# Batch 1's attention two pairs at a time, with masked copies, in every second gap of the dense groups; a shorter path from batch 0's passes to its transform

### Which function is being tuned?

```python
# attention: 2 batches x 8 heads, 768 steps, head size 48, state 48 x 48
for t in range(S):
    y[t] = r[t] @ (state + outer(u * k[t], v[t]))
    state = w[t][:, None] * state + outer(k[t], v[t])
# second layer: x is (2, 768, 384)
u = x + real(fft(fft(x, axis=tokens), axis=channels))
x = u + relu(layernorm(u) @ w_ch1) @ w_ch2          # 384 -> 1536 -> 384
# third layer: gated MLP with a 768 x 768 product over tokens
h = gelu(x @ w_in); a, v = halves(h)
x = x + (a * (w_sg @ (layernorm(v) * g) + b_sg)) @ w_out
```

### Which lines change?

- Pairs 4 to 7 also run two at a time (4 with 5, 6 with 7). From level 1 on ACT makes masked copies of the right blocks, over all 128 rows, with a per-row scale of 1 or 0 from two new columns of UCOL; they go into UR and UK, which are free after level 0. The scores of levels 1 to 5 are then products over 128 rows in PSUM bank 0 or 1, and POOL's update of R waits for ACT's copies instead of for TensorE.
- The plan lays a level of both pairs into about every second gap. Level 0 of pairs 4 and 5 comes after token groups 2 and 4, level 1 and 2 in the channel transform, levels 3 to 5 and all tails in the dense groups. `within` is one unit, the state chain is two units instead of three.
- POOL's order: batch 0's weight pieces 0 to 2 come first, and pair 4 starts after batch 0's XL; then levels of both pairs alternate, with low pieces between.
- SP: UCOL first; pieces 4 to 11 all before the waits for pairs 6 and 7.
- Start: the bonus constant has its own semaphore, a first dummy activation (WARM) is put ahead of ACT's work, and DVE scales the keys of pairs 0 and 1.
- Batch 0's last passes: scores of pair 4 are gone from between them, `within(3)` is ahead of the chunk states, DVE copies KT[3], and the folds of batch 0 start once three of the four token sums are there.

```diff
-        plan = {("tokens", 0): [("score", 4, 3)],
-                ("tokens", 1): [("score", 4, 4)],
...
-                ("channels", 5): [("across", 4)],
-                ("channels", 6): [("score", 5, 0)]}
+        plan = {("tokens", 2): [("first", 4)],
+                ("tokens", 4): [("first", 5)],
+                ("channels", 1): [("level", 4, 1)],
+                ("channels", 5): [("level", 4, 2)]}
...
+            return [[("kt", q)] + more, [("kv", q), ("chain", q, 1, 5)], [("chain", q, 6, 10)], [("within", q)], [("across", q)]]
+        units = [[("level", 4, 3)], [], [("level", 4, 4)], [], [("level", 4, 5)]] + tail(4, []) + tail(5, [])
+        units += [[("prepare", 6)], [("first", 6)], [], [], [("prepare", 7)], [("first", 7)]]
+        for lev in range(1, NLEV):
+            units += [[], [("level", 6, lev)]] if lev < 4 else [[("level", 6, lev)]]
+        units += [[]] + tail(6, []) + tail(7, [("fold", 4, 7, 0), ("fold", 4, 7, 1)])
+        units += [[("fold", 7, 8, 0), ("fold", 7, 8, 1)]]
...
+            sp.dma_start(UCOL[:, :], ucol).then_inc(s_bonus, 16)
             load_kw(0)
...
-            for n in range(4, 8):
+            for n in range(4, first_pieces):
                 load_piece(n)
...
+            for q in range(6, NPAIR):
+                sp.wait_ge(s_y, q - 1)
+                load_kw(q)
+                load_r(q)
+                load_v(q)
...
-                    if q < LANES:
-                        pool.wait_ge(s_rm, copied(q, lev))
-                    else:
-                        pool.wait_ge(s_scores, step(q, lev))
+                    pool.wait_ge(s_rm, copied(q, lev))
...
+            for n in range(3):
+                low_piece(n)
             pool.wait_ge(s_y, 3)
             pool.dma_start(W2H[:, :], w2).then_inc(s_cast1, 16)
+            pool.wait_ge(s_xl, NC // 2)
+            for q in range(4, 6):
+                decays(q, 0)
+            for q in range(4, 6):
+                level(q, 0)
+            for n in range(3, 6):
+                low_piece(n)
+            for q in range(4, 6):
+                level(q, 1)
             first_deviation(0)
             low_piece(6)
+            for q in range(4, 6):
+                level(q, 2)
             low_piece(7)
+            for lev in range(3, NLEV):
+                for q in range(4, 6):
+                    level(q, lev)
+                if lev == 3:
+                    first_deviation(1)
+                low_piece(5 + lev)
+            low_piece(first_pieces - 1)
...
+            act.wait_ge(s_warm, 1)
+            act.activation(WARM[:, :], WARM[:, :], ACT.Copy, scale=1.0)
...
+                    to = right_queries(q, lev)[rows, :, a, :].rearrange("p c (m l) -> p c m l", l=length)
+                    if q < LANES:
+                        act.copy(to, queries).then_inc(s_rm, 1)
+                    else:
+                        act.activation(to, queries, ACT.Copy, scale=UCOL[:, HP + a:HP + a + 1]).then_inc(s_rm, 1)
...
+            def prepare_keys(q):
+                dve.wait_ge(s_kw[q], 16)
+                if q == 0:
+                    dve.wait_ge(s_bonus, 16)
+                keys = KW[q][:, 0, :]
+                dve.tensor_scalar(by_parity(UK[q][:, :], 0), by_parity(keys, 0), 1.0, None, ALU.mult).then_inc(s_uk_dve, 1)
+                dve.tensor_scalar(by_parity(UK[q][:, :], 1), by_parity(keys, 1), UCOL[:, q:q + 1], None, ALU.mult).then_inc(s_uk_dve, 1)
...
-            keep(4, 0)
+            dve.wait_ge(s_kt, 4)
+            for x in range(2):
+                dve.tensor_scalar(KT[3][:, 3 * x:3 * x + 3, :], tail_bank(3, x)[:, 0:3 * P].rearrange("p (c n) -> p c n", n=P),
+                                  1.0, None, ALU.mult).then_inc(s_ktsb3, 1)
             for part in range(2):
                 token_pairs(0, 2, part)
             for k in range(1, NCH - 1):
                 for q in range(2, 4):
                     next_state(q, k)
-            keep(4, 1)
-            keep(4, 2)
-            for part in range(2):
-                token_pairs(2, 4, part)
+            token_pairs(2, 4, 0)
             fold(0, 0)
+            token_pairs(2, 4, 1)
+            fold_low(0, 0)
             fold(0, 1)
...
-            score(4, 0)
-            within(2, 0)
-            within(2, 1)
+            for q in range(2, 4):
+                within(q, 0)
+                within(q, 1)
             chunk_states(2)
             chunk_states(3)
-            score(4, 1)
-            within(3, 0)
-            within(3, 1)
             across(2)
             across(3)
-            score(4, 2)
```

More of the change, by code:

```diff
@@ L70, in sem @@
             return ctx.enter_context(nc.semaphore(name))
-        def after(engine, s, n):
-            if n > 0:
-                engine.wait_ge(s, n)
         cursor = [0]
@@ L100, in build @@
         VE2 = sb("VE2", [P, NC])
-        UCOL = sb("UCOL", [P, HP])
+        UCOL = sb("UCOL", [P, HP + 2])
+        WARM = sb("WARM", [P, 1])
         MASK = sb("MASK", [P, (1 + MASKED) * (C // 2)])
@@ L326, in build @@
         gaps = [(n, f, part) for n in range(2) for f in range(KF + 2) for part in range(2) if (f < KF if part == 0 else f >= 2)]
         def tail(q, more):
-            return [[("kt", q)] + more, [("kv", q), ("chain", q, 1, 3)], [("chain", q, 4, 7)], [("chain", q, 8, 10)],
-                    [("within", q, 0), ("within", q, 1)], [("across", q)]]
-        levels = [[]] + [[("score", 5, lev)] for lev in range(1, NLEV)] + tail(5, [("prepare", 6)])
-        levels += [[("score", 6, lev)] for lev in range(NLEV)] + tail(6, [("prepare", 7)])
@@ L334, in build @@
-        levels += [[("score", 7, 0)], [("fold", 4, 7, 0)], [("score", 7, 1)], [("fold", 4, 7, 1)]]
-        levels += [[("score", 7, lev)] for lev in range(2, NLEV)] + tail(7, [])
-        levels += [[("fold", 7, 8, 0), ("fold", 7, 8, 1)]]
-        assert len(levels) <= len(gaps) - 7
-        plan |= dict(zip(gaps, levels))
+            return [[("kt", q)] + more, [("kv", q), ("chain", q, 1, 5)], [("chain", q, 6, 10)], [("within", q)], [("across", q)]]
+        units = [[("level", 4, 3)], [], [("level", 4, 4)], [], [("level", 4, 5)]] + tail(4, []) + tail(5, [])
@@ L644, in move @@
                 act.wait_ge(s_picked, picks(q, MASKED - 1))
-                src = right_scores(q, NLEV - 1) if q < LANES else scores(q)[:, :, :, half:C]
+                src = right_scores(q, NLEV - 1)
                 for x in range(2):
@@ L675, in attend @@
                         prepare(q)
-                    if unit == "score" and more[0] == NLEV - 1:
+                    if unit == "first" and q % 2:
+                        right_blocks(q - 1, 1)
+                        right_blocks(q, 1)
+                    if unit == "level" and more[0] < NLEV - 1:
+                        right_blocks(q, more[0] + 1)
+                        right_blocks(q + 1, more[0] + 1)
+                    if unit == "level" and more[0] == NLEV - 1:
                         move(q)
+                        move(q + 1)
                     if unit == "kt":
@@ L761, in _ @@
                 fold_high(0, g)
-            attend(("tokens", 0))
+            prepare(5)
             transform_high(0)
-            for part in (0, 1, 2, 4, 5):
-                attend(("channels", part))
+            attend(("channels", 1))
             for n in range(CHUNKS):
@@ L771, in _ @@
                         high_u(n, t)
+                    if n == 0:
+                        attend(("channels", 5))
                 relu_chunk(n)
@@ L888, in attend @@
                 for unit, q, *more in plan.get(gap, ()):
-                    if unit == "score":
+                    if unit == "first":
+                        keep(q, 0)
+                    if unit == "level":
                         keep(q, more[0])
+                        keep(q + 1, more[0])
                     if unit == "chain":
@@ L965, in spectrum @@
                 if b == 0:
-                    for part in range(3):
-                        attend(("channels", part))
+                    attend(("channels", 1))
                 add_u(b, 0)
@@ L1269, in attend @@
                 for unit, q, *more in plan.get(gap, ()):
-                    if unit == "score":
+                    if unit == "first":
+                        score(q, 0)
+                    if unit == "level":
                         score(q, more[0])
+                        score(q + 1, more[0])
                     if unit == "kt":
```

176 lines of the change are left out of this document (79 added, 97 removed).

### Where does the old version spend its time?

How to read it: one execution, slowest core, us unless ns; L and a number is a source line. 1 busy time by engine, 2 the same in 40 slices (tenths; PEclk the granted TensorE clock), 3 DMA queues, 4 the chain that set the end, 5 groups by cost and what they waited for, 6 DMA issues and landing times.

```text
span 482.1 us, 11350 instructions
## 1 busy us (share of the span) xinstructions
PE 417.8 (87%) x4832; PEld 396.7 (82%) x4832; DVE 259.4 (54%) x511; ACT 145.8 (30%) x299; POOL 160.0 (33%) x174
## 2 busy tenths in 40 slices
PE   0667657389799669999999899999999999999997
PEld 0556656378689558999999799999989999989997
DVE  2668756756854223563344715321269775389572
ACT  0786540232114004212122111121145522257120
POOL 1887651373253064132140206750001601007000
PEclk9978878799899959999999999999999999999999
DMA  8914081921400500000000394520000000100002
GB/s 293 390 34 177 2 319 46 350 59 44 173 19 3 189 1 3 2 3 2 1 1 1 112 376 104 160 66 1 0 3 0 1 1 33 67 0 2 0 2 98
DMA packets 10418, 37.87 MB, mean 79 GB/s; under 512 B 1408, under 2 KB 3200, under 8 KB 9600
## 3 DMA queue, kind: packets, MB, share of 16 engines
q1 hardware_dynamic: 9360, 24.16, 14.8%
q0 software_dynamic: 1008, 12.99, 7.0%
HBM read 34.78 MB, written 2.36 MB: 77 GB/s over the span
## 4 chain that ended last, share of the span: by engine, by line
PE 65%; issue 17%; POOL 8%; DVE 5%; ACT 3%; DMA 1%; SPq 1%; POOLq 0%; DVEq 0%; ACTq 0%
PE PS L1164 18%; PE PS L1166 17%; PE PS L1165 17%; PE PS L1201 4%; POOL R L476 3%; PE PS L1244 2%; POOL WP L458 1%; DMA IDENT<-ident_dram 1%; DVE ST L874 1%; POOL W2L L492 1%; PE PS L1255 1%; PE PS L1223 1%; PE PS L1339 1%; PE PS L1346 1%; PE PS L1193 1%
## 5 line engine op out<-in xcount | busy, mean ns | idle before, releaser
L997 DVE SCALAR_TENSOR_TENSOR HL<-PS,HH 128x384 fp32r<-128x384 f32 x48 | 26.8, 558 | 85.4 <-ACT HH L717 85.3
L476 POOL TENSOR_TENSOR R<-R,WP 128x384 f32<-128x384 f32 x40 | 43.2, 1080 | 66.7 <-PE PS L1201 60.1
L717 ACT ACTIVATE HH<-PS 128x384 fp32r<-128x384 f32 x48 | 23.6, 492 | 125.8 <-PE PS L1166 125.8
L836 DVE TENSOR_TENSOR KW<-KW,WP 128x384 f32<-128x384 f32 x40 | 31.9, 800 | 41.0 <-PE PS L1201 29.5
L1164 PE MATMUL PS<-UTH,W1H 128*128 128x384 f32 x144 | 51.6, 358 | 1.3 <-DVE UTL L959 1.3
L1164 PE MATMUL PS<-W2H,HH 128*128 128x384 f32 x144 | 50.2, 349 | 0.0
L1165 PE MATMUL PS<-UTL,W1H 128*128 128x384 f32 x144 | 49.5, 344 | 0.0
L1166 PE MATMUL PS<-UTH,W1L 128*128 128x384 f32 x144 | 49.5, 344 | 0.0
L1166 PE MATMUL PS<-W2H,HL 128*128 128x384 f32 x144 | 48.6, 337 | 0.0
L1165 PE MATMUL PS<-W2L,HH 128*128 128x384 f32 x144 | 48.6, 337 | 0.0
L1166 PE MATMUL PS<-SGH,ZL 128*128 128x384 f32 x96 | 32.1, 334 | 0.0
(11 more groups left out here) (132 smaller groups left out, 1035.5 us busy)
## 6 DMA issues: line engine op xcount, KB each, us to landing
KW<-kw_dram SPq DMA_DIRECT2D x8, 768.0 KB, 6.0
RAW<-w_dram SPq DMA_DIRECT2D x12, 384.0 KB, 7.1
R<-r_dram SPq DMA_DIRECT2D x8, 384.0 KB, 6.4
V<-v_dram SPq DMA_DIRECT2D x8, 288.0 KB, 7.4
W1H<-w_dram POOLq DMA_DIRECT2D x1, 2304.0 KB, 9.7
W2H<-w_dram POOLq DMA_DIRECT2D x1, 2304.0 KB, 9.6
SGH<-w_sgt_dram POOLq DMA_DIRECT2D x1, 2304.0 KB, 11.8
RAW<-w_sgt_dram SPq DMA_DIRECT2D x6, 384.0 KB, 3.2
```

The source lines that it names most:

```text
L476: pool.tensor_tensor(right, right, left_decay.broadcast_to([P, S // length // 2, length]), ALU.mult).then_inc(s_upr, 1)
L717: act.activation(HH[:, f % HSLOT, :], hidden_bank(n, f), ACT.Relu).then_inc(s_hh, 1)
L836: dve.tensor_tensor(left, left, right_decay.broadcast_to([P, S // length // 2, length]), ALU.mult).then_inc(s_upk, 1)
L997: dve.scalar_tensor_tensor(HL[:, f % HSLOT, :], hidden_bank(n, f), 0.0, HH[:, f % HSLOT, :].bitcast(F32), ALU.max, ALU.subtract).then_inc( ...
```

### What were the times without the change?

| | us |
|---|---|
| median of 3 runs (lowest, highest) | 488.76 (483.39, 492.10) |
| profiled execution, its own time | 483.93 |
| its span | 482.1 |
| PE busy | 417.8 (87%) |
| DVE busy | 259.4 (54%) |
| POOL busy | 160.0 (33%) |
| ACT busy | 145.8 (30%) |

### What happened to the run time?

The edit saved 3.2% of the run time.

The changed kernel takes 469.88 us (median of 4 runs, 467.97 to 472.61) against 486.52 (median of 4, 483.39 to 492.10, run on the same chip), a ratio of 0.968 with the 95% interval 0.958 to 0.978. A ratio is taken without the slowest executions of a kernel, a median is taken over all, so the two need not agree to the last digit (469.88 over 486.52 is 0.966). The forecast of 466 was 3.9 us too low and the range, 454 to 479, held it. The profiled execution is the slowest of the four, 472.61 with a span of 470.8. So on the forecast's own basis, one profiled execution against the other, 22.4 us were expected and the span gave 11.3 (482.1 to 470.8).

The account below looks back on a forecast made before the run. TensorE was taken as full from about 240 us, the time to be had in the first 180 us. Terms -3.7 - 6.9 - 5.6 - 12.1 + 3.9 + 2 = -22.4 took 483.93 to 461.5, as a median 466; range 454 to 479.

Parts of the forecast that it names:

- Start: Before attention's first work: POOL's first update of R at 10.7 instead of 14.44 us, -3.7 (bounds -2.5 and -4.5).
- Passes to the transform: Batch 0's attention to its transform: first transform product at 86.0 instead of 92.87, -6.9 us (bounds -4 and -8).
- Transform to first MLP product: Batch 0's transform to the first MLP group: 31.0 us instead of 36.6, -5.6 (bounds -9 and +1).
- Dense groups: MLP groups: -12.1 us for the idle hole, +3.9 for pair 4's tail and scores, +2 for two-pair levels.
- the hole: TensorE idle at 163.8 to 173.2 us, POOL waiting for late weight pieces: 9.4 idle plus 2.7 half clock, -12.1.
- B: Rival: POOL bounds the two-pair levels, 5.0 against 4.8 us, R lengthened to 1.4; 10 us lost, 476; chance 0.20.
- C: Rival: slower, ACT's right blocks wait for POOL's second R and hold the next HH; 34 us, 500; chance 0.05.
- E: Rival: short path eaten by KW5's landing, `prepare(5)` holding AH, and pieces late again; 484; chance 0.05.
- The rule on tiles: Batch 1's scores: by parallel tiles alone, half as many padded records save nothing; rows read as a tenth saved.

Follow-up runs that it names:

- prep5_later: The changed kernel with ACT's `prepare(5)` moved from ahead of batch 0's high halves to the gap behind token group 2: 467.26 us, ratio 0.966.
- un_alone: The changed kernel with `prepare(5)` moved behind token group 2 and POOL kept idle while DVE normalises the first three tiles: 465.70 us, ratio 0.962.
- sp_back: The changed kernel with weight pieces 10 and 11 issued behind the loads of pair 7 again: 470.83 us, ratio 0.966 to the kernel before.
- start_sp: The kernel before with only the changed start and weight pieces 10 and 11 issued ahead of pair 7's wait: 470.08 us, ratio 0.971.
- best: The changed kernel with `prepare(5)` later, POOL idle during the UN, second normalising at f = 8, tile 5's channel product ahead of the first transpose: 462.59 us, ratio 0.957.
- norm_later: The changed kernel with the second normalising of the next half batch at f = 8 instead of f = 6: 466.05 us, ratio 0.965.
- after: The profiled execution of the changed kernel itself, without further edits: 472.61 us, the slowest of four with median 469.88.
- low67_early: The changed kernel with POOL's low pieces 6 and 7 ahead of the first deviation and of level 2 of pairs 4 and 5: 470.10 us, ratio 0.972.
- low_later: The changed kernel with POOL's low pieces 3 to 5 behind level 1 of pairs 4 and 5 instead of ahead: 467.95 us, ratio 0.960.
- sp_only: The kernel before with only SP's order changed, weight pieces 10 and 11 ahead of the wait for pair 7: 474.29 us, ratio 0.968.
- start_only: The kernel before with only the changed start (UCOL first, WARM, keys of pairs 0 and 1 scaled on DVE): 481.56 us, ratio 0.986.

### Why was the prediction right, and where it was not?

- **Start**, -3.7. R came 4.15 us earlier. `across(1)` ended at 59.89, only 1.6 earlier, in the profiled execution, but in the twelve profiles with the new start it ended between 53.4 and 59.9, on average at 56.7, against 61.5 and 61.3 with the old one. So about -4.7 on average. That is of the forecast's size, within a scatter of 6.5 us; the profiled execution was the latest of the twelve.
- **Passes to the transform**, -6.9. Measured -7.5. The transposes start 4.85 us behind the end of `across(1)` instead of 6.4 (1.6 forecast, 1.6 found).
- **Transform to first MLP product**, -5.6. Measured +1.7. This is the step that failed: "the scores of level 1 start at 101.7 without a stall, 0.7 us of margin", and "`prepare(5)` (2.2 us) stands on ACT before AH: 0.3 us". Those scores started 19.7 us behind the transform's start (103.52), not 15.7. The landing itself was forecast well (9.6 us after the issue, measured 10.1); what hangs on it was not: AH waited for `prepare(5)`, AL and then pair 4's keys and pick on DVE waited for AH, and score (5, 0) for the pick. That is worth 2.3 us (prep5_later), not 0.3. The delay of UN by POOL was in the forecast as one instruction each, but not as idle time of TensorE, and costs 0.9 more (un_alone); nor was the lower clock behind it, 2.8 in the executions in which it comes. And I counted pair 4's tail as moved, without asking what it had covered: before, `within(4)` (1.87 us at 119.19) ran while the statistics were made, and TensorE was idle 1.34 us before the transpose. Now nothing lay there, and the idle time was 3.60. A product put there instead, with the edits to `prepare(5)` and to POOL, brings 30.1, against the 31.0 of the forecast, in an execution without the lower clock there. So the sum held for a kernel with these holes filled, not for this one. In sp_back's execution the same code measures -1.1, so 4.5 us of the miss are there at either clock.
- **Dense groups**, -12.1 for the hole, +3.9 + 2 for the rest. The hole alone is -11.1 (start_sp). The rest is +7.2 (118.3 less 111.1): 3.7 us more busy time of TensorE and 3.5 us more idle, against 3.9 and 2 in the forecast. Some 1.5 of the busy time is the lower clock behind `within(5)`, which sp_back didn't meet; moving one normalising takes back 0.6 of the idle time. Forecast in sum -6.2, found -3.9.
- **The sum.** -1.6 - 7.5 + 1.7 - 3.9 = -11.3. Against the forecast's -22.4 the profiled execution misses 7.3 in the bridge, 2.3 in the dense groups and 2.1 in the start, and has 0.6 more on the path. That is 11.1 in all, yet the median misses by only 3.9: the forecast had added 4.5 for a profiled execution faster than its median, and the one after is 2.7 slower than its own. The closeness of the median is luck in good part, then, and the range was wide enough for both.
- **The rivals.** B, POOL as the bound of the two-pair levels, did not happen: ACT's HH waited for nothing but PE, an update of R took 0.93 us and not 1.3 to 1.4, and TensorE's idle time in the first quarter of the dense stretch was 0.5 us. C didn't either. Half of E was true, in a place of its own: the late landing of pair 5's load did hold AH, but it cost some 2 us, not 18.
- **The rule on tiles.** Two scores as 48 products over 128 rows take 1.62 us, two scores of 48 records each at 64 rows 1.86; over 18 scores a tenth is saved. But a single score alone takes 0.92 us as 24 products over 128 rows (115.58 in best) and 0.93 as 48 of 64 rows. So half as many records save nothing by themselves. What is saved comes where two scores follow each other without a dense group between. The forecast read the tenth as a gain of the padded form, as its row of before was already one of two pairs in a run (1.55). The Trainium skill's TensorEngine Tiling (Array Packing), Key Properties, says that different tiles can execute in parallel. That padding gives up this parallel work is the forecast's inference from it, and the trace of single scores agrees. Whether two scores of 64 rows side by side in a dense gap would save as much, no run here tried.

What the change as a whole shows: by the same profiles start_sp and the change reach batch 1's transform at 238.6 and 240.4. The path's 7.5 us were paid back as 1.7 in the bridge and 7.2 in the dense groups (in sp_back's execution, -1.1 and 7.3). Here work that left a serial path had covered waits there and found too few where it went. With some of the waits it left behind closed (best), 7.3 us of the median come back.

### What carries over to other kernels?

Before a unit of work is moved off a path, write down which wait it covers there: its cost may already be hidden, and the hole stays. Look for in-order queues in which a load that nobody waits for yet stands behind a wait for somebody's output; here one such edit was worth about 11 us, and the same fault came back as soon as the output came later. When two engines slow each other, reordering may only move the delay along the chain, as it did here; it went away where one of them was idle on purpose. And where one profile of a stretch is compared with another, take in a stretch that both share: here the same code took 35.5 and 38.3 us, which is more than most of the edits were worth.

### What did the runs show of the hardware?

- **POOL and DVE.** Three UN (a tensor_scalar of 384 fp32 elements on SBUF, with per-row operands) take 1.26 us with POOL idle, 2.44 beside two updates of R and 3.34 beside a W2L of 1.79 us and an update. A waiting POOL was the faster one. The Trainium skill's GPSIMD Engine Reference, in its Specifications, gives the SBUF interfaces as shared with VectorE, with contention for instructions in a 2-port mode or with two SBUF inputs; the trace agrees, and the price, about 2.7 times, is from these runs.
- **Clock.** The same wait of TensorE at the same place was followed by either level. Behind 3.60 or 3.61 us before the first transposes the granted clock was 0.50 in the changed kernel and in norm_later, and 1.00 in sp_back. From there to the first MLP product took 8.4, 8.3 and 5.6 us. Behind 1.55 to 1.58 us before `within(5)` it was 0.64 to 0.78 in five profiles (after, low67_early, low_later, prep5_later, un_alone) and 1.00 in sp_back; behind 1.02 us it fell to 0.57 in best and stayed at 1.00 in norm_later. Behind 1.34 us before the first transposes it was 1.00 in the kernel before and in start_sp, and 0.57 in sp_only. The other waits on the bridges, of 2.17 to 4.89 us, were followed by a lower clock (0.50 to 0.69 over the next 4 us). So from these rows the length of a wait alone doesn't tell the clock behind it.
- **Scatter.** Executions of the same first instructions reached the end of `across(1)` anywhere from 53.4 to 59.9 us. The stretch 50 to 60 us had granted clock 0.66 where it ended at 59.9 and 59.5 (after, start_sp), and 0.83 where it ended at 55.3 (start_only), so the clock goes with a part of it; what sets it, and why it differs between executions, stays open. One profile can't price a change in the start to better than 3 us.
